# Joining two value blocks of the attention into one slot, turning the next inputs earlier, and splitting the last output tile

## The diff under test

For halves 2, 4 and 6 (the loops of halves 1, 3 and 5) the local and the strided values stand together in slot 12. The strided values then lie in the upper half of their PSUM banks, TensorE doesn't wait for the local copy between them, and VectorE waits for both before it copies. The mixes for the next half go to slots 13 and 14, their low parts to 15 and 16. In these same loops the transpositions of half h + 2's q and k stand in slots 6, 7, 10 and 11, not 12, 14, 16 and 18; the program of SyncE that loads these rows is not changed. At the border to the gated convolution ScalarE, not VectorE, makes the high part of x2, two slots earlier, and the last `gate_v` stands ahead of the last but one `low_w_out`. The very last output tile is computed, copied and stored in two halves of 256 columns. `PLACES` has new offsets for TensorE's program.

```diff
-    PLACES = ((248, 69, 142, 215), (239, 59, 135, 211), (126, 176, 226, 20), (29, 93, 157, 221), (136, 186, 236, 30), (39, 103, 167, 231))
+    PLACES = ((254, 81, 160, 239), (7, 84, 160, 237), (200, 43, 141, 240), (7, 85, 163, 241), (204, 46, 144, 242), (10, 89, 168, 247))
+    JOINED = ((1, 2, 4, 12), (1, 5, 9, 12))
     SECOND = ((2, 3, 5, 7), (5, 6, 9, 11))
     TURN = (1, 3)
-    MIX_LOCAL, MIX_STRIDED = 10, 14
+    MIX, MIX_JOINED = (10, 14), (13, 14)
+    LOW, LOW_JOINED = (12, 16), (15, 16)
+    TURNS, TURNS_JOINED = (12, 14, 16, 18), (6, 7, 10, 11)
...
+    X2_FIRST = 3
...
+        def parts_of_tile(b, t):
+
+            return 2 if b == B - 1 and t == NT[b % 2] - 1 else 1
+
+        def part_of_row(part, parts):
+            return slice(DM // parts * part, DM // parts * (part + 1))
...
+        def joined(h):
+
+            return h in (2, 4, 6)
+
         def of_slot(h, step, slot):
-            return [i for i, at in enumerate(SECOND if h == 1 else PLAN) if at[step] == slot]
-
-        def strided_out(c, pairs, which):
+            plan = SECOND if h == 1 else JOINED if joined(h) else PLAN
...
+        def strided_column(h):
+
+            return BANK // 2 if joined(h) else 0
...
-                    wait(pe, o_copied, n)
+                    wait(pe, o_copied, block_at(h) if joined(h) else n)
...
-                                o0 = JH * THREE * at
+                                o0 = strided_column(h) + JH * THREE * at
...
                 if e:
                     pe.wait_ge(a_done, READS_A * GROUPS * (b + 1))
                     pe.wait_ge(u_done, ADDS * GROUPS * (b + 1))
-                    for q in range(FT):
-                        mm = out_tile(NT[0], q)
-                    mm.then_inc(out_done, 1)
+                    parts = parts_of_tile(b, NT[0])
+                    for part in range(parts):
+                        for q in range(FT):
+                            mm = out_tile(NT[0], q, part, parts)
+                        mm.then_inc(out_done, 1)
...
+                    if h == NH - 1 and X2_FIRST <= slot < X2_FIRST + len(PIECES):
+                        k = slot - X2_FIRST
+                        x0, x1 = PIECES[k]
+                        act.wait_ge(x2_loaded[k], 16)
+                        nc.scalar.copy(x2_hi[:, x0:x1], x2_raw[:, x0:x1]).then_inc(x2_hi_done, 1)
...
+                    parts = parts_of_tile(b, t)
+                    for part in range(parts):
+                        act.wait_ge(out_done, outs_before(b) + t + 1 + part)
+                        cols = part_of_row(part, parts)
+                        nc.scalar.copy(ob[:, slot, cols], ps[:, OUT_BANKS[t] + part, cols]).then_inc(ob_done, 1)
...
-                wait(dve, o_done, n + 1)
+                wait(dve, o_done, block_at(h + 1) if joined(h) else n + 1)
...
-                        for t0, at in ((0, MIX_LOCAL), (PAIRS, MIX_STRIDED)):
+                        for t0, at, low in zip((0, PAIRS), MIX_JOINED if joined(h + 1) else MIX,
+                                               LOW_JOINED if joined(h + 1) else LOW):
                             if slot == at:
                                 mix_k(h + 1, t0)
                                 mix_k(h + 1, t0 + 1)
-                            if slot == at + 2:
+                            if slot == low:
                                 low_xk(h + 1, t0)
                                 low_xk(h + 1, t0 + 1)
                     if slot in (14, 16, 18):
                         gate_v(h, (slot - 14) // 2)
-                    if h < NH - 2 and slot in (12, 14, 16, 18):
-                        turn(h + 2, h % 2, (slot - 12) // 2)
+                    turns = TURNS_JOINED if joined(h + 1) else TURNS
+                    if h < NH - 2 and slot in turns:
+                        turn(h + 2, h % 2, turns.index(slot))
                     if not ahead:
-                        if 5 <= slot < 5 + len(PIECES):
-                            k = slot - 5
-                            x0, x1 = PIECES[k]
-                            dve.wait_ge(x2_loaded[k], 16)
-                            nc.vector.tensor_copy(x2_hi[:, x0:x1], x2_raw[:, x0:x1]).then_inc(x2_hi_done, 1)
-                            low_x2(0, k)
+                        if X2_FIRST < slot <= X2_FIRST + len(PIECES):
+                            low_x2(0, slot - X2_FIRST - 1)
...
+            gate_v(NH - 1, KT - 1)
             low_w_out(2)
-            gate_v(NH - 1, KT - 1)
```

More of the change, by code:

```diff
@@ L298, in stores_in @@
                 return 0
-            n = sum(1 for t in range(NT[b % 2]) if t % ORING == slot) + (1 if b % 2 and slot == 0 else 0)
+            n = sum(parts_of_tile(b, t) for t in range(NT[b % 2]) if t % ORING == slot) + (1 if b % 2 and slot == 0 else 0)
             return n + stores_in(b - 1, slot)
@@ L365, in residues, with strided_out @@
             return min(THREE, STRIDE - THREE * tile)
+        def joined(h):
+            return h in (2, 4, 6)
         def of_slot(h, step, slot):
-            return [i for i, at in enumerate(SECOND if h == 1 else PLAN) if at[step] == slot]
-        def strided_out(c, pairs, which):
+            plan = SECOND if h == 1 else JOINED if joined(h) else PLAN
+            return [i for i, at in enumerate(plan) if at[step] == slot]
+        def strided_column(h):
+            return BANK // 2 if joined(h) else 0
+        def strided_out(h, pairs, which):
             r0, r1 = (THREE * SET_S, STRIDE) if which else (0, THREE * SET_S)
             bank = values_bank(0, which)
-            src = ps[:, bank + pairs[0]:bank + pairs[-1] + 1, 0:JH * (r1 - r0)].rearrange("p a (r j) -> p a r j", j=JH)
+            c, x0 = h % 2, strided_column(h)
+            src = ps[:, bank + pairs[0]:bank + pairs[-1] + 1, x0:x0 + JH * (r1 - r0)]
+            src = src.rearrange("p a (r j) -> p a r j", j=JH)
             dst = xT[:, PAIRS + pairs[0]:PAIRS + pairs[-1] + 1, 1:1 + S].rearrange("p a (j r) -> p a r j", r=STRIDE)
@@ L481, in store_out @@
                 for t in range(NT[e]):
-                    sp.wait_ge(ob_done, outs_before(b) + t + 1)
                     to = stored[t % ORING]
+                    if parts_of_tile(b, t) == 1:
+                        sp.wait_ge(ob_done, outs_before(b) + t + 1)
                     if e and t == 0:
@@ L488, in store_out @@
                         first_row = REST + P * (t - e)
-                        sp.dma_start(out[b, first_row:first_row + P, :], ob[:, t % ORING]).then_inc(to, 16)
+                        parts = parts_of_tile(b, t)
+                        for part in range(parts):
+                            if parts > 1:
+                                sp.wait_ge(ob_done, outs_before(b) + t + 1 + part)
+                            cols = part_of_row(part, parts)
+                            sp.dma_start(out[b, first_row:first_row + P, cols], ob[:, t % ORING, cols]).then_inc(to, 16)
             sp.wait_ge(o_copied, block_at(NH))
@@ L925, in project_out, with out_tile @@
                 e = b % 2
-                def out_tile(t, q):
+                def out_tile(t, q, part=0, parts=1):
                     f = tile_of(q)
+                    cols = part_of_row(part, parts)
                     toks = slice(P * t + REST * (1 - e), P * t + REST * (1 - e) + P)
                     for n, (g, w) in enumerate(((g_hi, wb_hi), (g_hi, wb_lo), (g_lo, wb_hi))):
-                        mm = nc.tensor.matmul(ps[:, OUT_BANKS[t], :], g[:, f, toks], w[:, f, :],
+                        mm = nc.tensor.matmul(ps[:, OUT_BANKS[t] + part, cols], g[:, f, toks], w[:, f, cols],
                                               start=(q == 0 and n == 0), stop=(q == FT - 1 and n == 2))
@@ L1065, in _ @@
                         high_xr(h, slot)
+                    if slot >= 1:
+                        mlp(h, slot - 1)
                     if h == NH - 1 and slot == FT + 1:
@@ L1071, in _ @@
                             nc.scalar.copy(wi_hi[:, op], part_of_wi(wi_raw, op)).then_inc(wa2_hi_done, 1)
-                    if slot >= 1:
-                        mlp(h, slot - 1)
                     if h < NH - 1:
-                        for t0, at in ((0, MIX_LOCAL), (PAIRS, MIX_STRIDED)):
+                        for t0, at in zip((0, PAIRS), MIX_JOINED if joined(h + 1) else MIX):
                             if slot == at + 1:
@@ L1194, in gated_conv @@
                     slot = t % ORING
-                    act.wait_ge(out_done, outs_before(b) + t + 1)
                     if b == 0 and t == 0:
@@ L1201, in gated_conv @@
                     wait(act, stored[slot], 16 * before)
-                    nc.scalar.copy(ob[:, slot], ps[:, OUT_BANKS[t], :]).then_inc(ob_done, 1)
+                    parts = parts_of_tile(b, t)
+                    for part in range(parts):
+                        act.wait_ge(out_done, outs_before(b) + t + 1 + part)
+                        cols = part_of_row(part, parts)
```

(3 more changed lines are left out.)

## The program it belongs to

```python
def _attn_ref(q, k, v):                      # (4, 8, 576, 64), stride = 32
    scores = scale * np.matmul(q, k.transpose(0, 1, 3, 2))
    rel = pos[:, None] - pos[None, :]
    mask_local = (rel >= 0) & (rel < stride)
    mask_strided = (rel >= 0) & (pos[None, :] % stride == pos[:, None] % stride)
    # heads 0..3 local, 4..7 strided
    ...
    return np.matmul(softmax(np.where(masks, scores, -1e9)), v)

def _moe_ref(x, mu_k, mu_r, w_k, w_v, w_r):  # x (4, 576, 512), w_k (512, 1024)
    x_prev = x shifted by one position
    xk = mu_k * x + (1.0 - mu_k) * x_prev
    xr = mu_r * x + (1.0 - mu_r) * x_prev
    k = np.maximum(xk @ w_k, 0.0)
    return sigmoid(xr @ w_r) * (k * k @ w_v)

def _moe2_ref(x, w_in, conv_w, w_out):       # w_in (512, 1024), 3 taps
    h = np.maximum(x @ w_in, 0.0)
    conv_out = sum over 3 taps of conv_w[k] * shifted h
    return h * sigmoid(conv_out) @ w_out
```

## Where the time went without the edit

| | before |
|---|---|
| time, median of 3 runs (lowest, highest) | 514.67 us (514.64, 517.99) |
| profiled execution: its own time; span | 515.66 us; 513.9 us |
| PE (TensorE) busy | 505.0 us (98%) |
| DVE (VectorE), ACT (ScalarE), POOL (GpSimd) busy | 382.4, 307.0, 138.2 us |
| chain that ended last | PE 92%, DVE 5%, issue 2% |
| granted TensorE clock, mean | 0.997 of full |
| load of raw q or k, from issue to landing, median | 1.9 us |
| store of an output tile, from issue to landing, median | 2.1 us |
| a 128x288 wide matmul to the next one, by their starts | 0.13 us |

### Its profile

The page is one execution under the profiler, slowest core; times in us unless marked ns, Lnnn a source line. Parts: engine busy times, 40 slices in busy tenths (PEclk is TensorE's granted clock), DMA queues, the critical chain, the costliest instruction groups (busy, mean ns, idle before and its releaser), DMA issues.

```text
span 513.9 us, 15586 instructions
## 1 busy us (share of the span) xinstructions
PE 505.0 (98%) x6109; PEld 467.4 (91%) x6109; DVE 382.4 (74%) x913; ACT 307.0 (60%) x816; POOL 138.2 (27%) x170
## 2 busy tenths in 40 slices
PE   8899999999999999999999999999999999999997
PEld 7577989999999999999999999998998899889985
DVE  4769895787776697667685599699689919986990
ACT  3489369088096295294493584378378527855752
POOL 8029964164023372021462251600000000000000
PEclk9899999999999999999999999999999999999999
DMA  9992324354244253233213604232204020410003
GB/s 203 203 277 53 64 63 96 69 143 84 49 102 76 69 134 65 77 64 60 86 48 121 252 12 155 78 100 100 82 1 161 17 87 0 163 72 11 2 0 102
DMA packets 102173, 46.26 MB, mean 90 GB/s; under 512 B 91477, under 2 KB 91605, under 8 KB 102101
## 3 DMA queue, kind: packets, MB, share of 16 engines
q1 hardware_dynamic: 97150, 37.62, 28.4%
q0 software_dynamic: 2208, 6.98, 3.8%
q10 hardware_dynamic: 2742, 0.66, 0.8%
HBM read 32.26 MB, written 12.98 MB: 88 GB/s over the span
## 4 chain that ended last, share of the span: by engine, by line
PE 92%; DVE 5%; issue 2%; ACT 0%; DVEq 0%
PE ps L931 20%; PE ps L772 8%; PE ps L773 8%; PE ps L774 8%; PE ps L826 6%; PE ps L827 6%; PE ps L828 6%; PE ps L874 6%; PE ps L876 6%; PE ps L877 6%; PE ps L758 5%; PE ps L635 3%; PE ps L697 2%; PE ps L678 2%; PE ps L834 2%
## 5 line engine op out<-in xcount | busy, mean ns | idle before, releaser
L565 POOL TENSOR_TENSOR k_lo<-k,k_hi 128x288 fp32r<-128x288 f32 x64 | 61.7, 975 | 113.6 <-ACT k_hi L992 113.2
L826 PE MATMUL ps<-k_hi,wb_hi 128*128 128x288 f32 x256 | 76.2, 297 | 0.2 <-issue 0.2
L827 PE MATMUL ps<-k_lo,wb_hi 128*128 128x288 f32 x256 | 75.5, 295 | 0.0
L828 PE MATMUL ps<-k_hi,wb_lo 128*128 128x288 f32 x256 | 75.4, 295 | 0.0
L874 PE MATMUL ps<-x_hi,wi_hi 128*128 128x288 f32 x224 | 66.0, 295 | 1.1 <-DVE x2s L1354 1.0
L772 PE MATMUL ps<-xk_hi,wa_hi 128*128 128x288 f32 x224 | 66.4, 296 | 0.0
L876 PE MATMUL ps<-x_lo,wi_hi 128*128 128x288 f32 x224 | 66.3, 296 | 0.0
L773 PE MATMUL ps<-xk_lo,wa_hi 128*128 128x288 f32 x224 | 66.1, 295 | 0.0
L774 PE MATMUL ps<-xk_hi,wa_lo 128*128 128x288 f32 x224 | 66.0, 295 | 0.0
L931 PE MATMUL ps<-wb_hi,g_hi 128*128 128x512 f32 x144 | 56.9, 395 | 0.0
L931 PE MATMUL ps<-wb_lo,g_hi 128*128 128x512 f32 x144 | 56.9, 395 | 0.0
(11 more groups left out here) (131 smaller groups left out, 1267.1 us busy)
## 6 DMA issues: line engine op xcount, KB each, us to landing
x_raw<-x2d SPq DMA_DIRECT2D x12, 576.0 KB, 5.7
x2d<-xt POOLq DMA_DIRECT2D x8, 576.0 KB, 3.9
out_dram<-ob SPq DMA_DIRECT2D x16, 256.0 KB, 2.1
raw<-in_q_dram SPq DMA_DIRECT2D x96, 36.0 KB, 1.9
raw<-in_k_dram SPq DMA_DIRECT2D x96, 36.0 KB, 1.9
x2d<-x2s SPq DMA_DIRECT2D x4, 576.0 KB, 3.5
wk_raw<-in_moe_w_k_dram SPq DMA_DIRECT2D x4, 512.0 KB, 7.9
wv_raw<-in_moe_w_v_dram SPq DMA_DIRECT2D x4, 512.0 KB, 5.4
```

The source lines that it names most:

```text
L565: nc.gpsimd.tensor_tensor(k2_lo[:, m], k2[:, m % K2RING], k2_hi[:, m].bitcast(F32), ALU.subtract).then_inc(k2_done, 1)
L826: nc.tensor.matmul(dst, wb_hi[:, f, cols], k2_hi[:, f, :], start=(f == 0), stop=False)
L827: nc.tensor.matmul(dst, wb_hi[:, f, cols], k2_lo[:, f, :], start=False, stop=False)
L828: mm = nc.tensor.matmul(dst, wb_lo[:, f, cols], k2_hi[:, f, :], start=False, stop=(f == FT - 1))
```

## On the chip

The edit cost 3.3% of the run time.

| | before | after |
|---|---|---|
| time, median of 6 runs each (lowest, highest) | 515.64 us (514.64, 517.99) | 533.16 us (529.52, 535.02) |
| profiled execution: its own time; span | 515.66; 513.9 us | 534.75; 533.0 us |
| PE busy | 505.0 us (98%) | 507.3 us (95%) |
| DVE, ACT, POOL busy | 382.4, 307.0, 138.2 us | 375.4, 310.9, 134.6 us |

The kernel is slower by 3.3%: the ratio is 1.033, 95% interval 1.031 to 1.036. The work of the engines is about the same; TensorE stands idle longer. The next fence is from the page after: the engines' busy time, the chain that ended last, and the costliest group with idle time ahead of it.

What follows compares the result with a forecast made beforehand. TensorE, busy for 98% of the span, was taken to bound the kernel. A loss of 4.3 us from the earlier turning less 1.8 us of savings turned 514.7 into 517.2 us, range 511.8 to 519.8 us.

Steps and rivals of the forecast that it cites:

- the early turning: Half 1's loop: VectorE waits for half 3's k, TensorE stalls some 4 us, the loop ends about 4.3 us later.
- the new placement: New offsets of TensorE's program, in half 1's loop: whatever they win of 1.24 us, the loads take back.
- issue gap: Half 1's loop: a gap of 1.24 us before the change; whatever is won of it, the loads take back.
- The join: Values blocks in three loops: one small block's edges saved in each, about 0.2 us, together about 0.5 us.
- Border and end: Border: earlier gating removes the 1.02 us wait for x2s; end: split last tile shortens copy and store by about 0.3 us.
- all three forecast savings: Join about 0.5 us, border wait 1.02 us, split last tile about 0.3 us; together 1.8 us.

## Review

### Why the prediction was wrong

The forecast was 517.2 us with a range to 519.8; measured was 533.2. The prediction had the early turning about right and missed the largest cost altogether.

**The main cause is the padding of the program.** The new offsets for the loops of halves 2 and 4 stand 98 or 99 instructions apart where two slots hold 48, so `addr_align` puts in 50 NOPs at each of four places (2 before). TensorE's sequencer takes 73 to 76 ns for each, 3.7 us for 50, and only about 2.5 us of matmuls stand queued ahead. The rest is a gap, eight times 1.1 to 1.8 us, with 0.2 us of slower matmuls behind each; the two loops grew from 37.2 and 37.1 to 43.6 and 43.4 us, 12.6 of the 19.1 us by which the profiled span grew. With 2 NOPs at those places the loops took 37.1 us each and the kernel 524.3 us, not 533.2. With the same number of NOPs spread over seven places they took 38.2 and 38.7 us, and only the place right behind the small matmuls of the values, with a boundary of the 256-instruction frame among its NOPs, had a gap. And 64 more NOPs at four places of the kernel before, nothing else changed, took it from 515.6 to 526.8 us (one run), with that loop grown by 12.8 us.

**The step that failed** is the one on the new placement. The prediction named it only as something that might win back an issue gap of 1.24 us (it won nothing: the gap was 1.17 us after), and put its cost at nothing without a reason. It could have been priced beforehand: the old offsets of half 2's loop, 126, 176, 226, stand 50 apart and pad with 2 NOPs; the new ones, 43, 141, 240, stand 98 apart in loops whose slots the change leaves alone. So each had to be padded with about 50, and the trace before shows 28 NOPs spanning 2.1 us.

**The early turning was priced nearly right.** It was forecast that VectorE, in program order, would stand in slot 6 of half 1's loop until half 3's k had landed, hold the relu of tile 6, stall TensorE for some 4 us, and lengthen the loop by 4.3 us. VectorE stood for 8.8 us, the relu ran at 88.98 us (forecast 88.3), the stall was 4.14 us, and the loop grew by 5.94 us. The missing part is the clock: behind the stall it was granted at 0.52 for 3.5 us, which costs 1.6 us. The size is also in part luck: in two other executions with the same program up to there the stall was 3.0 and 1.5 us, not 4.1. With the turning back in late slots the loop took 38.9 us and the kernel 3.8 us less; late in that loop alone it took 5.4 us less than the same kernel with it early. In the loops of halves 3 and 5 VectorE was to wait for some 2 and 4 us without holding TensorE; it waited 1.8 and 3.7, and 2.0 and 3.8 us.

**The join saved nothing that shows.** It was forecast to give 0.5 us in three loops by one small block's edges less. The loops of halves 3 and 5, where neither of the two big costs acts, grew by 0.7 us each. Each has a gap of 0.5 to 0.6 us at slot 13, where 30 NOPs follow the small matmuls of both value blocks with little work queued ahead. A boundary of the 256-instruction frame lies among these NOPs, and when the sequencer stood still there for 1.0 us in another run with the same program of TensorE, the gap was 1.35 us; so part of it can be the boundary, and not the number of NOPs. Taken off, with the slower matmuls behind it, the loop of half 3 would be 36.0 us against 36.1 before, so by this estimate the join saves some 0.1 us a loop where 0.2 were forecast. No run shows the join without the gap.

**Border and end were about right.** Forecast 1.0 and 0.3 us, seen 1.15 us between the first and the last matmul of the gated convolution and the output tiles, and 0.64 us from the start of the last one to the end. That these 1.8 us equal the sum of all three forecast savings is chance: the join's share was missing, and the end gave twice what was forecast.

### What to carry to other kernels

Price padding like any other work of the sequencer: subtract what the code between two alignments holds from the distance of their offsets, and compare the time of the NOPs that remain with the work queued ahead (here 28 to 31 NOPs behind wide matmuls were free, 50 cost 1.1 to 1.8 us each time). Count also where the boundaries of the 256-instruction frame fall: among or right behind small matmuls one cost up to 1.9 us here. When a producer's work is moved ahead in an in-order engine, look up when its input lands, and what stands behind it in program order; and add to a stall of some microseconds the time at the lower clock that follows.

### What the runs showed of the hardware

- NOPs are recorded with 13 ns each but span 71 to 79 ns each when many follow one another. Pads of 16 to 31 behind wide matmuls left no gap, pads of 50 left 1.1 to 1.8 us, pads of 66 left 2.3 to 3.0 us, and 1.26 us where the matmuls ahead ran at the lower clock.
- Gaps lay exactly at a boundary of the 256-instruction frame: 1.93 us ahead of the last 7 matmuls of the joined values, and a standstill of 1.5 us between the 13th and the 14th of 16 NOPs, both within or behind the small matmuls of the values. The same boundary didn't cost the same each time: among the 31 NOPs of half 5's loop the sequencer stood still for 1.0 us in one run and for about 0.3 in another, with one program of TensorE.
- The granted clock fell to its lower level (0.50 to 0.53 of full, 1.2 GHz) for about 2 to 3.5 us behind idle stretches of 4.14, 3.00 (twice) and 2.40 us, and behind one of 1.93 us that followed small matmuls. It stayed at 1.00 behind those of 2.30, 1.83, 1.35 and 1.19 us. The length of the one gap doesn't decide it.
- The Trainium skill, "TensorE: Matmul & The Clock Gate", in its table of specifications, gives TensorE a queue of 64. From the first NOP to the end of the queued work the trace of the changed kernel shows 2.5 us, 19 wide matmuls with their weight loads or about 38 instructions, so no more than that was still to run when the first NOP was worked off. Whether the queue was full then no run shows.
